# Attention inverse in a fused attention and expert kernel: one 64-wide product moved to other PSUM columns, three moved to earlier places in the turn

### What does this kernel compute?

```python
def _attn_ref(q, k, v, beta):          # q, k, v: 4 x 8 x 768 x 48
    k_n = k / (np.linalg.norm(k, axis=-1, keepdims=True) + 1e-06)
    state = np.zeros((B, H, D, D)); y = np.zeros_like(q)
    for t in range(S):
        kt, vt, bt = k_n[:, :, t], v[:, :, t], beta[:, :, t, None]
        y[:, :, t] = np.einsum('bhd,bhde->bhe', q[:, :, t], state)
        v_old = np.einsum('bhde,bhd->bhe', state, kt)
        state = state + bt[:, :, :, None] * np.einsum('bhd,bhe->bhde', kt, vt - v_old)
    return y

def _moe_ref(x, w1, w2, w3, w_out):    # 3072 tokens, 384 -> 1024 -> 384
    return ((x @ w1) * (x @ w2) @ w3) @ w_out

def _moe2_ref(x, modality_id, w_gate, modality_bias, w1, w2):  # 8 experts
    logits = x @ w_gate + modality_bias[modality_id]
    e_idx = np.argmax(logits, axis=1)
    gate_w = softmax(logits)[arange(N), e_idx]
    for e in range(E):
        out[e_idx == e] = gate_w * (np.maximum(x[e_idx == e] @ w1[e], 0) @ w2[e])
    return out
```

### Which lines change?

`whole_x` no longer writes the columns of `back` but the upper 256 columns of banks 4 and 5 (`side`), which are free in that part of the turn. So it needs no longer wait until ScalarE has taken the transposed whole, and stands directly behind `whole_t`; `first_pair` of the next unit goes ahead of both, and the two copies on ScalarE stand together, the whole first. `errors` waits for the copy of the transposed whole instead of that of the whole, and moves from behind the key transposes to behind `next_pair` 2; `final` moves from behind the scores to behind `next_pair` 3. VectorE's `take_error` moves from behind its second dense slot to ahead of it, and `take_T` from behind the scores to ahead of its third dense slot. New waits: `whole_x` for the taken answers and the state of the step before, `past_values` for the copy of the whole, `first_pair` for the last level's copy in place of the fourth's. No instruction is added or removed besides waits.

```diff
--- before.py
+++ after.py
@@ -297,6 +297,12 @@
             return (lane_is[:, t, :], column_is[:, t, :]) if t < LISTED else \
                 (last_lane_is[:, t - LISTED, :], last_column_is[:, t - LISTED, :])
 
+        side = psum[:, YS:YS + 2, HH * R:2 * HH * R]
+
+        def side_of(g):
+            at = HH * R + g % HH * R
+            return psum[:, YS + g // HH, at:at + R]
+
         def by_side(ap):
             return ap.rearrange("p (o j) t -> p o j t", o=2)
 
@@ -762,7 +768,7 @@
             def take_whole_x(u):
 
                 act.wait_ge(q["whole_x_done"], u + 1)
-                nc.scalar.activation(flat_sides(inv[:, u % 2, 0]), back, ACT.Copy).then_inc(x_taken[LV + 1], 1)
+                nc.scalar.activation(flat_sides(inv[:, u % 2, 0]), side, ACT.Copy).then_inc(x_taken[LV + 1], 1)
 
             def take_told(d):
 
@@ -895,13 +901,11 @@
                 if live(u):
                     take_right(u, 1)
                 if live(u - 1):
+                    take_whole_x(u - 1)
                     take_whole_t(u - 1)
                 dense(u, 0)
                 if live(u):
                     take_right(u, 2)
-                if live(u - 1):
-                    take_whole_x(u - 1)
-                if live(u):
                     take_x(u, 2)
                 dense(u, 1)
                 if live(u + 1):
@@ -1300,17 +1304,17 @@
                     take_rest(u - 1)
                 if live(u):
                     pick_part(u, 2)
-                dense(u, 1)
                 if live(u - 1):
                     take_error(u - 1)
+                dense(u, 1)
                 if live(u):
                     pick_part(u, 3)
+                if live(u - 1):
+                    take_T(u - 1)
                 dense(u, 2)
                 if live(u + 1):
                     take_scores(u + 1, 0)
                     take_scores(u + 1, 1)
-                if live(u - 1):
-                    take_T(u - 1)
                 if live(u):
                     pick_part(u, 4)
                 dense(u, 3)
@@ -1469,7 +1473,7 @@
 
                 pe.wait_ge(q["t0_taken"], u + 1)
                 since(pe, right_taken[4], u)
-                since(pe, x_taken[4], u)
+                since(pe, x_taken[LV], u)
                 for g in range(H):
                     for x in range(2):
                         last = mm(pairs_of(g)[rows_of(x), 1, :], corr[rows_of(x), u % 2, 0, g, :],
@@ -1524,18 +1528,19 @@
 
             def whole_x(u):
 
-                pe.wait_ge(q["whole_t_taken"], u + 1)
+                since(pe, q["y_taken"], u)
+                since(pe, q["state_ready"], u)
                 for j in range(HH):
                     for o in range(2):
                         for x in range(2):
                             g = o * HH + j
-                            last = mm(back_of(g)[crossed(x, o)], corr[rows_of(x), u % 2, LV % 2, g, :],
+                            last = mm(side_of(g)[crossed(x, o)], corr[rows_of(x), u % 2, LV % 2, g, :],
                                       inv[rows_of(x), u % 2, 0, g, :], start=True, stop=True)
                 last.then_inc(q["whole_x_done"], 1)
 
             def errors(u):
 
-                pe.wait_ge(x_taken[LV + 1], u + 1)
+                pe.wait_ge(q["whole_t_taken"], u + 1)
                 pe.wait_ge(q["nm_ready"], u + 1)
                 for j in range(HH):
                     for part in range(2):
@@ -1560,6 +1565,7 @@
             def past_values(d):
 
                 pe.wait_ge(q["scores_taken"], 2 * min(d + 2, UNITS))
+                pe.wait_ge(x_taken[LV + 1], min(d + 1, UNITS))
                 since(pe, q["y_taken"], d)
                 since(pe, q["state_ready"], d)
                 since(pe, q["told_taken"], d)
@@ -1749,29 +1755,28 @@
 
             def turn(u):
                 step = 0 <= u - 1 <= UNITS
+                if live(u):
+                    first_pair(u)
                 if live(u - 1):
                     whole_t(u - 1)
-                if live(u):
-                    first_pair(u)
+                    whole_x(u - 1)
                 dense(u, 0)
                 if step:
                     past_values(u - 1)
-                if live(u - 1):
-                    whole_x(u - 1)
                 if live(u):
                     next_pair(u, 2)
+                if live(u - 1):
+                    errors(u - 1)
                 dense(u, 1)
                 if live(u + 1):
                     key_transposes(u + 1)
-                if live(u - 1):
-                    errors(u - 1)
                 if live(u):
                     next_pair(u, 3)
+                if live(u - 1):
+                    final(u - 1)
                 dense(u, 2)
                 if live(u + 1):
                     scores(u + 1)
-                if live(u - 1):
-                    final(u - 1)
                 if live(u):
                     next_pair(u, 4)
                 dense(u, 3)
```

### What did one profiled run look like?

How to read it: one execution, slowest core, us unless ns; L and a number is a source line. 1 busy time by engine, 2 the same in 40 slices (tenths; PEclk the granted TensorE clock), 3 DMA queues, 4 the chain that set the end, 5 groups by cost and what they waited for, 6 DMA issues and landing times.

```text
span 849.9 us, 29622 instructions
## 1 busy us (share of the span) xinstructions
PE 812.1 (96%) x11998; PEld 672.2 (79%) x11999; DVE 481.9 (57%) x909; ACT 341.2 (40%) x631; POOL 316.5 (37%) x365
## 2 busy tenths in 40 slices
PE   6799989999999999999999999999899999999995
PEld 2465557788778877887788779898799889998994
DVE  2787866765876587658756631558353334533331
ACT  1455554544654465446545532242322224222220
POOL 5466544444445444544453000930222222222221
PEclk9999999999999999999999999999999999999998
DMA  8445312210232022112211020143611110111111
GB/s 269 142 125 144 89 45 54 55 44 20 66 104 59 22 64 81 44 36 50 81 34 35 21 64 14 38 168 112 270 48 38 38 46 28 46 37 46 37 37 31
DMA packets 55914, 59.12 MB, mean 70 GB/s; under 512 B 28408, under 2 KB 48136, under 8 KB 54896
## 3 DMA queue, kind: packets, MB, share of 16 engines
q1 hardware_dynamic: 52272, 46.92, 18.8%
q0 software_dynamic: 3520, 10.44, 4.0%
HBM read 42.37 MB, written 10.63 MB: 62 GB/s over the span
## 4 chain that ended last, share of the span: by engine, by line
PE 85%; DVE 4%; POOL 3%; ACT 3%; issue 3%; DMA 1%; SPq 0%; ACTq 0%; DVEq 0%; POOLq 0%
PE banks L1660 23%; PE banks L1823 13%; PE banks L1839 13%; PE banks L1678 11%; PE banks L1623 3%; PE banks L1462 3%; PE banks L1856 3%; PE banks L1603 2%; PE banks L1507 2%; PE banks L1580 2%; PE banks L1591 1%; PE banks L1448 1%; PE banks L1723 1%; PE banks L1793 1%; PE banks L1569 1%
## 5 line engine op out<-in xcount | busy, mean ns | idle before, releaser
L1660 PE MATMUL banks<-xr,w12r 128*128 128x512 f32 x864 | 217.7, 402 | 0.9 <-DVE xr L1084 0.9
L1660 PEld LDWEIGHTS banks<-xr,w12r 128*128 128x128 f32 x864 | 158.2, 189 | 36.7 <-issue 1.6
L1823 PE MATMUL banks<-experts,xsr 128*128 (+1 forms) x486 | 120.2, 400 | 1.2 <-DVE xsr L1246 1.2
L1839 PE MATMUL banks<-experts,hTr 128*128 (+1 forms) x624 | 116.1, 341 | 1.5 <-DVE hTr L1348 1.5
L1678 PE MATMUL banks<-kept,hr 128*128 128x392 f32 x576 | 111.5, 346 | 0.0
L624 POOL TENSOR_TENSOR nm<-am,planes_sb 128x256 f16<-128x256 f32 x48 | 38.5, 802 | 192.7 <-DVE xfin L1037 185.9
L1839 PEld LDWEIGHTS banks<-experts,hTr 128*128 128x128 f32 x624 | 108.4, 188 | 1.8 <-issue 1.7
L1823 PEld LDWEIGHTS banks<-experts,xsr 128*128 128x128 f32 x486 | 89.2, 188 | 20.9 <-DVE xsr L1246 1.4
L1678 PEld LDWEIGHTS banks<-kept,hr 128*128 128x128 f32 x576 | 101.0, 188 | 2.2
L748 ACT ACTIVATE inv<-banks 128x512 f16<-128x512 f32 x96 | 57.2, 596 | 81.7 <-PE banks L1507 52.1
L1015 DVE STREAM_TRANSPOSE corr<-picked 128x512 f16<-128x512 f16 x96 | 68.3, 712 | 3.3
(11 more groups left out here) (184 smaller groups left out, 1251.9 us busy)
## 6 DMA issues: line engine op xcount, KB each, us to landing
raw<-in_moe_w SPq DMA_DIRECT2D x6, 1536.0 KB, 9.5
kq<-in_qT SPq DMA_DIRECT2D x24, 256.0 KB, 2.7
kept_rows<-rows SPq DMA_DIRECT2D x7, 770.0 KB, 4.4
vals<-in_v SPq DMA_DIRECT2D x25, 192.0 KB, 2.8
kraw<-in_k SPq DMA_DIRECT2D x24, 192.0 KB, 2.5
w3T<-in_w3T SPq DMA_DIRECT2D x8, 512.0 KB, 5.1
w<-in_w SPq DMA_DIRECT2D x8, 384.0 KB, 4.2
xT<-yT SPq DMA_DIRECT2D x96, 32.0 KB, 1.9
```

The source lines that it names most:

```text
L1660: last = mm(psum[:, UP + w, :], w12r[:, p, w, k, j * P:(j + 1) * P], xr[:, r, k, :], start=(k == 0 and p == r), stop=(k == KT - 1 and p == 1))
L1823: last = mm(psum[:, f, :], xsr[:, w, p, k, :], experts[:, bass.ds(slot * (2 * WE) + at, FF // 2)], start=(k == 0 and p == r), stop=(k == K ...
L1839: last = mm(psum[:, 4 + w, 0:DM], hTr[:, p, k, :], experts[:, bass.ds(slot * (2 * WE) + at, DM)], start=(k == 0 and p == r), stop=(k == FT ...
```

### How fast was the old version?

| | |
|---|---|
| time, median of 3 runs | 852.25 us (851.9 to 852.52) |
| the profiled execution | 851.73 us, span 849.9 us, mean granted clock 0.991 |
| busy share of the span | PE 96%, PE weight load 79%, VectorE 57%, ScalarE 40%, GpSimd 37% |
| chain that ended last | PE 85%, VectorE 4%, GpSimd 3%, ScalarE 3%, issue 3%, DMA 1% |

### What was expected?

TensorE itself was taken as the limit, busy 98.65 of 100 us from 300 to 400 us. Vanishing waits of 0.6 + 0.2 + 1 = 1.8 us, less about 0.6, leave a 1.2 us gain: 851.0 us, between 848.8 and 853.2.

### Faster or slower?

The kernel now needs 0.7% more time.

The kernel after takes 858.62 us (median of 6 runs, 856.66 to 860.78) against 852.32 us before: ratio 1.007, 95% interval 1.0053 to 1.0087. It is slower by 6.3 us. Its first profiled execution took 856.66 us with a span of 854.9 us, a second one 858.33 us with 856.5 us.

A forecast was written before the change was run, and what follows sets the result against it.

The forecast's parts named there:

- 1.8 us of waits that vanish: TensorE's waits for the whole's copies (0.6 and 0.2 us) and about 1 us at the doubling levels, at best.
- the sum's minus term: About 0.6 us taken back from the 1.8 us for new waits of the past values and the final product.
- the past values' new wait: Past values wait for the copy of the whole in turns where ScalarE is late; within the 0.6 us taken back.
- the final product's wait for the error, which now comes a dense slot sooner: Final product on TensorE waits for the error, now a dense slot sooner; within the 0.6 us taken back.
- in most turns TensorE should be later than VectorE there: At the final product behind the error: a full dense slot lies between, so TensorE should mostly come later than VectorE.
- the 0.6 and 0.2 us of waits for the whole's copies: The whole's wait for the transposed whole's copy, 0.6 us, and the error's for the whole's copy, 0.2 us, can vanish.
- the doubling levels' waits for VectorE's part: Doubling levels wait 5.1 us in nine places for VectorE's transposed part; about 1 us of it was to vanish.
- The strongest rival: Final product stalls behind the error, 0.15 us in each of 23 turns: 3.4 us more, 855.7 us; chance of slower 0.15.

### Why was the prediction wrong?

**What was predicted.** A gain of 1.2 us, to 851.0 us: 1.8 us of waits that vanish, less 0.6 us for new ones. Measured: 858.6 us, slower by 6.3 (ratio 1.007, 1.0053 to 1.0087).

**The main cause.** (The whole is the inverse put together from its levels, the error its residual, and the final product the correction by it.) VectorE works through its instructions in program order, and the change put its copy of the error, 0.65 us, ahead of its second dense slot. In the five turns in which a new group of tokens begins, this slot holds the split that makes the group's inputs ready for the first expert layer, and TensorE waits for it at the group's first product. Four kernels take the change apart:

| what of the change is in | us | ratio to before, 95% interval |
|---|---|---|
| the whole in its new columns and the first pair ahead alone | 853.6 | 1.0018 (1.0004 to 1.0033) |
| also the errors sooner on TensorE | 855.2 | 1.0026 (1.0012 to 1.004) |
| also VectorE's copy of the error ahead of its dense slot | 858.7 | 1.0065 (1.0046 to 1.0084) |
| also the final product and T sooner: the whole change | 858.6 | 1.007 (1.0053 to 1.0087) |

Between neighbouring rows the intervals lie apart at the third step alone: one copy of 0.65 us, moved by one slot on an engine that is busy 57% of the time, costs 3.5 of the 6.3 us. With it TensorE stands 0.84 us instead of 0.25 at the group's first product, in each of the five turns, and from the end of VectorE's part of level two to that product it is 1.32 us instead of 0.72. In two of these turns the granted clock was low for longer with the copy ahead, which adds to it in the trace. In the whole change the final product stands in this gap and waits for the copy itself, and the product behind it waits 0.25 us as before, so the waits of that trace do not point at the split.

How the copy's 3.5 us arise in the whole change is shown only in part. Its five turns in which a group begins take 106.2 and 106.8 us in the two profiles, against 104.5 in the second kernel of the table; but the kernel before took 106.6 there as well, as it had a longer stretch at the lower clock in one of them and in two others a late transfer, told of below. In turn 21, which neither touches, the kernel before takes 20.5 us, the second of the table 20.6, the third 21.2 and the whole change 20.9. So the whole change loses some 0.4 us in such a turn, about 2 us in five (an estimate from these times). The past values' wait is longer as well with the final product and T sooner (0.63 us instead of 0.26 in two of the turns right behind such a turn).

**The step that failed** is the sum's minus term: about 0.6 us for the past values' new wait and for "the final product's wait for the error, which now comes a dense slot sooner", on the ground that "in most turns TensorE should be later than VectorE there, as a full dense slot lies between". Even the two waits that it names came to 3.3 to 3.5 us in the profiles after: 2.2 us in three turns for the past values, 1.1 to 1.3 in 7 or 8 turns for the final product. The ground held in most turns, but not in those in which a group begins: there VectorE finishes the part of level two only 0.05 to 0.06 us before TensorE starts the third level, so nothing of the dense slot is left between them. And the delay that the copy brings to everything behind it on VectorE stands nowhere in the sum, as the copy's effect was looked for in the final product alone; it measured 3.5 us. The turn from which the prediction's rows come, 300 to 321 us, is not one in which a group begins.

**The gain.** Of the 1.8 us, the 0.6 and 0.2 us of waits for the whole's copies did vanish. So did the doubling levels' waits for VectorE's part in turns 10, 14 and 18, 0.8 us in all, in every kernel with the new columns, near the 1 us reckoned. The total does not show it: it is 4.4 and 4.1 us in the two profiles after, against 5.1 before, as 1.5 us in turn 17 came in with the late transfer. With the whole's new columns alone the kernel was not faster than before (853.6 us), as the past values now wait for the whole's copy (1.5 us in three turns of that run's trace, 2.2 us in the kernel after).

**The other side.** The strongest rival was near the right place, the final product behind the error, priced at 0.15 us in each of 23 turns, 855.7 us, with a chance of 0.15. The rows it was read from give less: the third level ends at 314.11 us and the error at 314.14. In the traces the wait is 0.16 us, but in 7 or 8 turns only, 1.1 to 1.3 us in all, and with the final product put back alone nothing was won. So that the time moved to the rival's side is no merit of its mechanism.

**What stays open.** The other 2.8 of the 6.3 us: 1.3 us for the whole's new columns, an interval just clear of no change, and 1.6 us for the errors' place on TensorE, which is not shown. Three things in the traces may belong to it. The turns start 1.8 and 2.2 us later than before, with TensorE longer at the lower clock ahead of them; but 1.2 and 1.5 us of that are there before TensorE reaches the first product that the change moves, and in the four kernels with a wait less or parts of the change put back the turns start at 45.6 to 46.9 us, each in a single profile, too few to tie this to the change. The stands at fixed places of the instruction stream, told of below, are 3.1 and 3.8 us after against 1.95 before; the kernel with one wait less per turn has 2.25 us of them and still took 857.5 us, and the kernel with the copy and the final product put back has 4.0 and took 855.2. And there is the wait of 1.5 us in turn 17: ScalarE's half of the split waits 1.45 us there for the transfer of the attention's output. It is not new in kind: ScalarE waits for this transfer in one or two turns in which a group begins in every kernel of the series, 0.6 and 0.7 us in turns 9 and 13 of the kernel before, 0.86 and 0.69 in turns 17 and 21 of that kernel shifted by 128 instructions, 1.25 in turn 17 with the whole's new columns alone, and 0.4 there in the whole change shifted. So neither the copy nor the final product made it; what sets its place and length was not tried.

### What carries over to other kernels?

Before an instruction on a helping engine is moved up, look at what stands behind it in that engine's program order in every kind of turn, not only at its own consumer: here the turns in which a group begins decided, five of 24. When putting the consumer back wins nothing, look for who inherited the wait. The turns of this kernel also grew by 2 to 3 us in single traces when nothing but the position of TensorE's instructions changed, so one trace's stands are not the change's merit or fault.

### What did the runs show of the hardware that was not expected?

TensorE stands still at fixed places of its instruction stream. In the kernel after, the last of the 32 products of `changes` in turn 14 starts 1.50 us late, with nothing to wait for that the profile shows:

```profile
304.17 0.67 PE L1609 MATMUL banks<-am,rest 64*48 64x64 f32 x32
304.64 0.55 PE L1619 MATMUL banks<-rest,kb 64*48 64x48 f32 x31
306.69 0.24 PE L1619 MATMUL banks<-rest,kb 64*48 64x48 f32 x1 [1.50 <-issue]
```

The stands of this kind in the turns (those at the past values, which follow ScalarE's copy, aside) fall on instructions whose number is 193 more than a multiple of 256, in every kernel of the series, the shifted ones too, most of them within or just behind the row of 320 short instructions from the told values to `changes`, which takes some 3.3 us. The profile page's line "q8 instruction: 93, 1.52" (packets and MB) has packets of 16 KB; one of them starts at 304.4 us and lands at 305.4. The Trainium skill, "Runtime: NRT & Kernel Launch", section "Instruction fetch mechanics", says that instructions come in 16 KiB blocks of 256 and calls the cost of crossing a block's boundary "mostly hidden". The blocks agree with the trace; in the first profile of the kernel after no idle time shows at most boundaries in the turns, and 0.8 to 1.5 us at three of them.

The lower clock can follow a long stand. In the run with the whole's columns alone, TensorE stood 1.37 us in `changes` of turn 12; the granted clock right behind it (next to last but two columns: busy times of the engines, clock, DMA share, GB/s):

```profile
258.00:262.00 4.00, 2.31 (x141) 1.99 (x133) 1.31 (x2) 1.16 (x3) 2.76 (x3) 1.00 0.03 6
262.00:266.00 4.00, 4.00 (x23) 2.77 (x25) 1.22 (x3) 0.69 (x2) 1.73 (x1) 0.57 0.27 80
```

That turn took 23.9 us. In the kernel after, where the stand at the same place was 0.81 us, the clock stayed at 1.00 and the turn took 21.8. So a stand can cost more than its own length. It does not always: behind the stand of 1.50 us in turn 14 of the kernel after the clock stayed at 1.00, so the stand's length alone does not decide it. Ahead of the turns the lower clock comes sooner in the second profile after than in that of before: from 16 to 28 us the granted clock is 0.72 against 1.00.
